# Gated linear attention, mlp and top-2 experts: projections to q, k and v in three passes

### What is the reference?

```python
x = attention(q, k, v, a_re, a_im)          # (4, 768, 384)
h = maximum(x @ w_in, 0)                    # (4, 768, 1024)
x = h * sigmoid(conv3(h)) @ w_out           # (4, 768, 384): the mlp output
logits = x @ w_gate                         # the two largest of 4 experts count
for e in range(4):
    q, k, v = x @ wq[e], x @ wk[e], x @ wv[e]       # 384 -> 64 each
    a = softmax(causal(q @ k.T / 8))
    out += weight[e] * (a @ v @ wo[e])
```

### What was edited?

The mlp output is kept as a high part (rounded to float32r by ScalarE's copy) and a low part (VectorE subtracts the high part from the bank). Each projection is the sum of three float32r products: high x high, high x low, low x high. The three weights are loaded raw into `attn` after the first batch's recurrence, and split by ScalarE and VectorE during the first mlp. The wait for `w_o` moves to its first use.

```diff
-        wq = sb("wq", [P, KT, E * HD])
-        wk = sb("wk", [P, KT, E * HD])
-        wvg = sb("wvg", [P, KT, E * HD + E])
+        wq = sb("wq_hi_lo", [P, 2, KT, E * HD], F32R)
+        wk = sb("wk_hi_lo", [P, 2, KT, E * HD], F32R)
+        wvg = sb("wvg_hi_lo", [P, 2, KT, E * HD + E], F32R)
...
+        with nc.sbuf_tensor("mlp_out_hi_lo", [P, 2, KT, S], F32R) as xT_both:
+            xT_hi, xT_lo = xT_both[:, 0], xT_both[:, 1]
...
-            for dst, src in ((wq, w_q), (wk, w_k), (wvg, w_vg), (wo, w_o)):
-                sp.dma_start(dst[:], src).then_inc(s_wc, 16)
+            sp.dma_start(wo[:], w_o).then_inc(s_wc, 16)
...
                     sp.wait_ge(s_y, NC * b + NC)
+                    if b == 0:
+                        for (_, raw), src in zip(split, (w_q, w_k, w_vg)):
+                            sp.dma_start(raw, src).then_inc(s_raw, 16)
                     load_v(b + 1)
...
-                    nc.scalar.activation(xT[:, k, n * NT:(n + 1) * NT], mlp_bank[u][:, 0:NT],
+                    nc.scalar.activation(xT_hi[:, k, n * NT:(n + 1) * NT], mlp_bank[u][:, 0:NT],
                                          ACT.Copy).then_inc(s_be, 1)
+
+            def weights_high(n):
+
+                w, raw = split[n]
+                if n == 0:
+                    act.wait_ge(s_raw, 48)
+                nc.scalar.activation(w[:, 0], raw, ACT.Copy).then_inc(s_wh, 1)
...
                     first_tap(b, mt)
+                    if b == 0 and 3 <= mt < 6:
+                        weights_high(mt - 3)
...
+            def weights_low(n):
+
+                w, raw = split[n]
+                dve.wait_ge(s_wh, n + 1)
+                TT(w[:, 1], raw, w[:, 0], ALU.subtract).then_inc(s_wl, 1)
+
+            def mlp_low(b):
+
+                for u in range(KT * NN):
+                    n, k = u // KT, u % KT
+                    own = slice(n * NT, (n + 1) * NT)
+                    dve.wait_ge(s_be, KT * NN * b + u + 1)
+                    TT(xT_lo[:, k, own], mlp_bank[u][:, 0:NT], xT_hi[:, k, own], ALU.subtract).then_inc(s_bl, 1)
...
+                    if b == 0 and 4 <= mt < 7:
+                        weights_low(mt - 4)
                 gate_h(b, MT - 1)
+                mlp_low(b)
                 if more:
                     cum(b + 1, 0, UNITS, HEAD, HEAD + 2)
...
                 if u == 0:
-                    pe.wait_ge(s_wc, 64)
-                    pe.wait_ge(s_be, KT * NN * b + KT)
+                    pe.wait_ge(s_wl, 3)
+                    pe.wait_ge(s_bl, KT * NN * b + KT)
                 if u == 3:
-                    pe.wait_ge(s_be, KT * NN * (b + 1))
+                    pe.wait_ge(s_bl, KT * NN * (b + 1))
...
+                w = {"v": wvg, "q": wq, "k": wk}[what]
+                for k in range(KT):
+                    for part, (x, r) in enumerate(((xT_hi, 0), (xT_hi, 1), (xT_lo, 0))):
+                        edge = {"start": k == part == 0, "stop": (k, part) == (KT - 1, 2)}
+                        if what == "v":
+                            last = MM(bank_u[:, 0:E * HD + E], x[:, k, i * P:(i + 1) * P], w[:, r, k, :], **edge)
+                        else:
+                            last = MM(bank_u[:, 0:NT], w[:, r, k, i * P:(i + 1) * P],
+                                      x[:, k, n * NT:(n + 1) * NT], **edge)
                 last.then_inc(s_p, 1)
```

More of the change, by code:

```diff
@@ L170, in program @@
         mask_parts = attn[:, attn.shape[1] - 4 * P:]
+        split, o = [], 0
+        for w in (wq, wk, wvg):
+            n = KT * w.shape[3]
+            split.append((w, attn[:, o:o + n].rearrange("p (k n) -> p k n", k=KT)))
+            o += n
+        assert o <= attn.shape[1] - 4 * P
         wide_weights = stage[:, 0:2 * E * HD]
-        xT = heads[:, 0:KT * S].rearrange("p (k s) -> p k s", k=KT)
         probT = xs[:, 2 * SHORT:2 * SHORT + PROBT * KEYS].rearrange("p (b s) -> p b s", b=PROBT)
@@ L232, in program @@
         s_w = sem("weights_loaded")
-        s_wc = sem("weights_c_loaded")
+        s_wc = sem("w_o_loaded")
+        s_raw = sem("projection_weights_loaded")
+        s_wh = sem("projection_weights_hi_ready")
+        s_wl = sem("projection_weights_lo_ready")
         s_a = [sem(f"gates_loaded_unit{u}") for u in range(UNITS)]
@@ L276, in program @@
         s_b2 = sem("mlp_products")
-        s_be = sem("mlp_copied")
+        s_be = sem("mlp_hi_copied")
+        s_bl = sem("mlp_lo_ready")
         s_p = sem("projections")
@@ L1485, in final @@
             def final(b, pair, side):
+                if b == pair == 0:
+                    pe.wait_ge(s_wc, 16)
                 pe.wait_ge(s_os[side], PAIRS * b + pair + 1)
@@ L1648 @@
     arrays = {k: np.ascontiguousarray(a) for k, a in arrays.items()}
-    nc = bacc.Bacc("TRN2", target_bir_lowering=False, num_devices=1)
+    nc = bacc.Bacc("TRN2", target_bir_lowering=False, num_devices=1, dynamic_dma_scratch_size=1024)
     args = [nc.dram_tensor(k, a.shape, mybir.dt.from_np(a.dtype), kind="ExternalInput").ap()
```

### What does the profiler show before the change?

The page is one execution under the profiler, slowest core; times in us unless marked ns, Lnnn a source line. Parts: engine busy times, 40 slices in busy tenths (PEclk is TensorE's granted clock), DMA queues, the critical chain, the costliest instruction groups (busy, mean ns, idle before and its releaser), DMA issues.

```text
span 800.4 us, 13045 instructions
## 1 busy us (share of the span) xinstructions
PE 690.8 (86%) x5208; PEld 514.9 (64%) x5208; DVE 571.1 (71%) x1114; ACT 397.4 (50%) x731; POOL 0.2 (0%) x4
## 2 busy tenths in 40 slices
PE   0025638899999999999999998999999999999998
PEld 0025526776656787875666787776566888776665
DVE  4999994899878569699787487998886366430441
ACT  6503053633657862533757753435667325334565
POOL 0000000000000000000000000000000000000000
PEclk9999665999999999999999999999999999999999
DMA  8484443410018732400048533300075140000001
GB/s 324 171 236 119 120 137 62 158 41 0 1 57 223 213 102 64 166 32 1 0 120 254 142 111 108 120 1 1 1 219 160 52 109 2 1 0 1 1 21 40
DMA packets 95836, 73.83 MB, mean 92 GB/s; under 512 B 10912, under 2 KB 87968, under 8 KB 95136
## 3 DMA queue, kind: packets, MB, share of 16 engines
q1 hardware_dynamic: 95776, 73.01, 30.4%
HBM read 49.34 MB, written 23.65 MB: 91 GB/s over the span
## 4 chain that ended last, share of the span: by engine, by line
PE 61%; DVE 29%; issue 3%; ACT 3%; DMA 3%; SPq 0%; DVEq 0%; ACTq 0%
PE wide L1419 7%; PE wide L1400 6%; PE bank L1470 5%; DVE cv L1032 5%; PE wide L1454 5%; PE wide L1296 5%; PE wide L1371 5%; PE bank L1488 4%; PE wide L1361 4%; DVE m L861 3%; PE wide L1308 3%; PE wide L1395 3%; DVE m L860 2%; DVE heads L1036 2%; PE bank L1371 2%
## 5 line engine op out<-in xcount | busy, mean ns | idle before, releaser
L1072 DVE TENSOR_REDUCE nmax<-wide 128x1 f32<-128x768 f32 (+2 forms) x96 | 55.3, 617 | 80.7 <-PE wide L1428 80.7
L1361 PE MATMUL wide<-x_hi_lo,win_hi 128*128 128x384 f32 x384 | 109.5, 355 | 0.9 <-DVE x_hi_lo L994 0.9
L1371 PE MATMUL wide<-heads,wout 128*128 128x384 f32 x256 | 89.6, 493 | 5.7 <-DVE heads L1036 5.7
L1361 PEld LDWEIGHTS wide<-x_hi_lo,win_hi 128*128 128x128 f32 x384 | 70.2, 189 | 6.1 <-issue 3.4
L1032 DVE SCALAR_TENSOR_TENSOR cv<-h,wconv,cv 128x768 f32<-128x768 f32 x64 | 64.8, 1013 | 12.9 <-ACT cv L606 11.1
L1296 PE MATMUL wide<-heads 96*128 96x128 f32 x384 | 55.7, 305 | 21.1 <-DMA heads<-heads_dram 21.1
L1371 PEld LDWEIGHTS wide<-heads,wout 128*128 128x128 f32 x256 | 46.9, 189 | 37.6 <-DVE heads L1036 11.6
L1296 PEld LDWEIGHTS wide<-heads 96*128 96x128 f32 x384 | 51.7, 216 | 25.6 <-DMA heads<-heads_dram 21.9
L1283 PE MATMUL wide<-ident,heads 96*128 96x96 f32 x160 | 19.3, 271 | 55.5 <-DMA heads<-heads_dram 55.5
L1419 PE MATMUL wide<-attn 64*128 64x512 f32 (+3 forms) x256 | 65.0, 482 | 2.3 <-ACT attn L629 2.3
L653 ACT ACTIVATE xs<-wide 128x896 f32<-128x896 f32 x48 | 44.1, 918 | 43.5 <-PE wide L1454 43.4
(11 more groups left out here) (141 smaller groups left out, 1366.5 us busy)
## 6 DMA issues: line engine op xcount, KB each, us to landing
heads<-heads_dram SPq DMA_DIRECT2D x96, 192.0 KB, 3.6
araw<-a_in SPq DMA_DIRECT2D x12, 768.0 KB, 6.5
araw<-qk_in SPq DMA_DIRECT2D x12, 768.0 KB, 6.6
heads_dram<-m SPq DMA_DIRECT2D x24, 384.0 KB, 3.0
heads_dram<-araw SPq DMA_DIRECT2D x24, 384.0 KB, 3.3
v<-v_in SPq DMA_DIRECT2D x4, 1536.0 KB, 6.7
out_dram<-h SPq DMA_DIRECT2D x24, 192.0 KB, 2.3
wout<-w_out_t SPq DMA_DIRECT2D x1, 1536.0 KB, 12.0
```

Of the source, the lines that this page charges most:

```text
L1072: dve.tensor_reduce(nmax[:, t, side:side + 1], slot_scores(t, side), AXX, ALU.max, negate=True).then_inc(s_nm, 1)
L1361: last = MM(low[u % 2][:, 0:NT], w[:, k, mt * P:(mt + 1) * P], xs[:, k, n * NT:(n + 1) * NT], start=(k == 0 and part == 0), stop=(k == KT ...
L1371: last = MM(mlp_bank[u][:, 0:NT], wout[:, mt, k * P:(k + 1) * P], hgate(mt)[:, n * NT:(n + 1) * NT], start=(mt == 0), stop=(mt == MT - 1))
```

### What were the times without the change?

| what | value |
|---|---|
| median of the runs | 797.3 us |
| the profiled execution's own time | 802.16 us |
| its span in the trace | 800.4 us |
| TensorE matmul busy | 690.8 us (86%) |
| VectorE busy | 571.1 us (71%) |
| ScalarE busy | 397.4 us (50%) |
| chain that ended last | TensorE 61%, VectorE 29%, ScalarE 3%, DMA 3% |

### What did the forecast say?

TensorE was taken to set the time where the projections run. +2.7 us for three batches, +2.7 for the weights' subtractions in the first mlp and -4.4 in the last batch gave +1.0, so 798.3 us; range 792.5 to 803.

### What happened to the run time?

The kernel now needs 1.5% more time.

The kernel after the change took 811.29 us (median of 4 runs, 807.44 to 813.97), the kernel before 797.89 us beside it: ratio 1.0154, 95% interval 1.0122 to 1.0187. It is slower by 13.4 us. The profiled execution of the kernel before had been one of its slowest, so the two spans, 809.3 and 800.4 us, lie only 8.9 us apart.

The account below looks back on a forecast made before the run.

Parts of the forecast that it names:

- chain of waits: Next batch's work behind the mlp: VectorE's subtractions delay its blocks, ScalarE's squares then hold a bank, TensorE starts 393.5 to 398.2.
- Shorter passes: v, q and k projections on TensorE: three-pass products take less time than today's, 4.4 us less work a batch.
- TensorE's wait for the bank: Fifth q/k projection: TensorE could start at 393.5 but starts near 398.2, after ScalarE's squares and the copy freeing the bank.
- +0.9 a batch: First three batches: late first scores, less the gain of three shorter projections, cost +0.9 us each, +2.7 in all.
- the scores 2.1 us late: First scores in three batches: start near 400.3 instead of 398.2; if not won back through the softmax, 802 us.
- three shorter projections: Projections on TensorE in each of the first three batches: give back 1.1 us of the first scores' lateness.
- The weights' split: First batch's mlp: three subtractions of 0.9 us for the weights join VectorE's work on the chain, +2.7 us.
- The later weight loads cost nothing: Loads of the weights, moved later by the change: no time added.
- Were ScalarE's queue not held, 787: ScalarE's queue at the projections: if it were not held, the kernel's time would fall to 787 us.

### Why was the prediction wrong?

The main cause of the loss is the six subtractions that stand in VectorE's queue ahead of the next batch's work. With them left out, and everything else of the change kept, the kernel took 790.0 us instead of 811.3: the three passes themselves make it faster than the 796.6 us of the kernel before. Each subtraction waits for a copy by ScalarE, so the cumulative products for the next batch, made in three blocks, come 5.3 us later in the batch; ScalarE, which has the squares of these blocks in its queue between the copies of the projections, frees a bank late; TensorE waits 4.57 us for that bank in three of four batches, and then runs at half its clock for a while.

A second cause is an address. The wider weights moved the buffers behind them to 32 bytes past a multiple of 256, and the kernel before with 32 unused bytes there and nothing else changed took 804.1 us instead of 796.9.

The Trainium skill, "TensorE: Matmul & The Clock Gate", section "Architectural detail: the array is 16× 32×32, not 1× 128×128", calls the queues of ScalarE and VectorE strict FIFO. The traces agree: no copy passed the squares, though its bank was ready; putting the copies ahead of the third squares in the program took 9.9 us off.

The prediction had the chain of waits right and failed in two steps: it charged TensorE's wait, but not the half clock behind it, and it put the moved buffers at nothing. Point by point, with stretches before the first mlp and behind each batch's third group of expert scores ("the third scores") compared with the kernel before that had only the change's smaller scratch for transfers (a trace of 794.0 us):

- **Shorter passes, forecast at 4.4 us a batch: right, a little too large.** The last batch, which has no next one to prepare, gained 3.88 us (27.73 to 23.85 from the first v projection to the third scores). The v passes of 260 columns took 129 ns (36 of them from 388.60 to 393.24), where 120 had been estimated.
- **TensorE's wait for the bank, forecast at 4.7 us (393.5 to 398.2 in the times of before): right.** It measured 4.57.
- **"+0.9 a batch" for the first three batches: wrong, and this is the first step that failed.** It took the scores 2.1 us late, took off 1.1 us for three shorter projections (which leaves 1.0, not 0.9), and let everything behind the wait run at full speed. Measured from the first v projection to the third scores were +3.05, +3.21 and +2.25 us, 8.5 in all instead of 2.7. The granted clock stood at 0.50 behind the wait, and a projection of 1.75 us took 3.25. With 24 products that nobody reads put into the wait, the clock stayed at 1.00, the kernel took 805.2 us, and the same stretch cost +1.2 a batch, near the forecast. The difference over the three batches, 4.9 us, is the price of the half clock.
- **The weights' split, forecast at 2.7 us: right.** The first mlp, from its first product to the first projection, took 62.57 us (145.45 to 208.02) instead of 60.24 (146.43 to 206.67): 2.33 us more. In three of the experiments that keep the split it was 3.9 us; there the granted clock also fell near the end of this mlp (a mean of 0.66 over 5 us in two of them), where it stayed at 1.00 here.
- **"The later weight loads cost nothing": wrong, the second step that failed; it looked only at the loads.** The time to the first mlp grew by 2.5 us, and that behind the third scores by 6.0, where nothing had been forecast. The packets of 512 bytes took 35.0 ns instead of 29.7. In the kernel before, moved by 32 bytes, the same two stretches grew by 3.4 and 4.8 us; with the subtractions left out of the change, 3.1 and 2.8 stay. With the buffers of the changed kernel put back, the packets took 29.7 ns again, but the median gained only 3.0 us with overlapping runs. So the size of this share within the 13.4 us stays open; that the address costs time does not. The smaller scratch for transfers, the other suspect, made no difference (795.9 against 796.6 us).
- **"Were ScalarE's queue not held, 787", a figure without its working:** with the copies put ahead of the third squares the kernel took 801.4. TensorE's wait was 1.96 us instead of 4.57, and neither the moved buffers nor VectorE's lateness had gone.

For the kernel without the subtractions the stretches add up, against that trace of 794.0 us: the four batches gain 15.0 us from the first v projection to the third scores, the split costs 2.3, and the time to the first mlp and that behind the third scores 3.1 and 2.8. That makes 6.8 us less, the difference of the spans (787.2 and 794.0).

### What carries over to other kernels?

An operation given to an engine with idle time is not free: in a queue kept in order, it delays all that stands behind it, and the next engine's queue can pass that on before the idle time is reached. When a forecast puts a wait on TensorE as long as the 4.57 us here, charge some of the work behind it at half clock too, or fill the wait. And when a buffer grows, look at where the buffers behind it now begin, and compare the time of the same packets before and after.

### What did the runs show of the hardware?

- Where the buffers of the 512-byte packets begin in a partition counts: at a multiple of 256 bytes the packets took 29.7 or 29.8 ns in the mean in four kernels (29.7 in the changed kernel with the filler), 32 bytes past it 35.0 to 35.7 in five. The median was 27 in both; the 75th percentile went from 27 to 41. The Trainium skill, "DMA: Bandwidth & Descriptors", section "How a descriptor splits into AXI transactions", says that a transaction must start at a multiple of 256 bytes and that one which does not fetches from the boundary below; by that rule 512 bytes from offset 32 take an estimated three transactions instead of two. The traces agree in direction; they do not show the transactions.
- The granted clock fell to its lower level behind all three waits of 4.57 us (means of 0.50, 0.50 and 0.54 over the 3.2 us behind them), and stayed at 1.00 behind all three waits of 1.80 us (the kernel before with the subtractions alone). Behind waits of 1.95 and 1.96 us (the changed kernel with the copies put first) the fifth q/k projection took 1.84 us in the first and third batch, but in the second the mean clock of the 4.6 us behind the wait was 0.66. The length of the wait alone does not tell.
